# Attention, routed experts and MLP in one kernel: six-chunk routing segments, early weight loads, one block, and the decayed state on ScalarE

### What is the reference?

```python
# 1: linear attention with a decayed state
for t in range(S):
    y[:, :, t] = r_t @ (state + (u * k_t) outer v_t)
    state = w[:, None] * state + k_t outer v_t
x = y as (3072, 384)
# 2: routed experts; a token with a skip score <= 0 passes through
do_compute = x @ w_skip > 0
e = argmax(xc @ w_gate);  gate = softmax(xc @ w_gate)[e]
out[do_compute] = xc + gate * (relu(xc @ w1[e]) @ w2[e])
# 3: dense MLP
h = x @ w_in
out = (h * tanh(softplus(h))) @ w_out
```

### Which lines change?

The decayed state is made by ScalarE, in eight scaled copies of 64 partitions, where GpSimd made one multiplication with a table. Routing goes by segments of six chunks (one batch; the last batch by four and two), with a scan for the running counts, and all 24 chunks of x keep a place of their own on the chip. The two blocks become one, so that no barrier stands between them; the list is cut in a first part, made before the first tile, and a rest, made behind the first tile's x_low. w1 and w2 of expert 0 and weight pieces 0 and 1 are loaded during the attention, later pieces two tiles ahead, in place of within the tile. The second half of the last tile's `down` and `weigh` is moved behind the turned rows of the first MLP group. The first three chunks' loads are issued together, and loops over batches are written out on TensorE and SyncE.

```diff
-            def next_state(b, c):                       (GpSimd)
-                pool.wait_ge(sum_ready, carried(b, c))
-                pool.wait_ge(state_read, carried(b, c - 2))
-                nc.gpsimd.tensor_tensor(state[:, (c + 1) % 2, :, :, 0:D], state_sum[:], decay[:], ALU.mult).then_inc(state_ready, 1)
+            def next_state(b, c):                       (ScalarE, after finish(b, c - 1))
+                act.wait_ge(sum_ready, carried(b, c))
+                act.wait_ge(state_read, carried(b, c - 2))
+                for q in range(PAIRS):
+                    for g in range(2):
+                        depth = slice(g * SLOT, (g + 1) * SLOT)
+                        ins = nc.scalar.activation(state[depth, (c + 1) % 2, q, g, 0:D], state_sum[depth, q, g, :], ACT.Copy,
+                                                   scale=w_pow[depth, POW - 1, q:q + 1])
+                ins.then_inc(state_ready, 1)
...
-    SEG = NC // 2
-    SEGS = NT // SEG
+    LAST = (4, 2)
...
+                nc.vector.tensor_tensor_scan(upto[size][:].rearrange("p g n -> p (g n)"), fresh[size][:].rearrange("p g n -> p (g n)"),
+                                             counted[size][:].rearrange("p g n -> p (g n)"), 0.0, ALU.mult, ALU.add).then_inc(step, 1)
...
+                    if c == 2 and not first:
+                        number(main_route, b - 1, NC, (b - 1) * NC)
...
+                    if c == 1 and not first:
+                        dve.wait_ge(logits_ready, done((b - 1) * NC + NC - 1))
+                        choose(main_route, b - 1, 0, NC)
+                    if c == NC - 1 and last:
+                        dve.wait_ge(logits_ready, done(NT - NC + LAST[0] - 1))
+                        choose(main_route, B - 1, 0, LAST[0])
...
+                if i >= NC + 2:
+                    sort_rows(i - NC - 2, (i - NC - 2) // NC)
...
-            sp.wait_ge(dec_ready, done(NT - 1))
-            load_w1(sp, 0, 0)
+                    if (b, c) == (1, 3):
+                        load_w1(sp, 0, 0)
+                    if (b, c) == (2, 0):
+                        load_w2(sp, 0)
+                    if (b, c) == (2, 3):
+                        load_piece(sp, 0, 0)
+                    if (b, c) == (3, 0):
+                        load_piece(sp, 1, 1)
...
+                    if c == 3 and last:
+                        w1_to_high(act, 0, 0)
...
-                def load_piece(t):
-                    sp.wait_ge(both_high, now(t - 1))
+                def next_piece(t, par):
+                    sp.wait_ge(both_high, now(t))
                     sp.sem_inc(sp_go, 1)
+                    load_piece(sp, t + 2, par)
...
-                n_used = used(pe)                       (each engine, start of the second block)
+                attend_pe(pe)
...
                 up(E - 1, 1)
-                down(E - 1)
+                down(E - 1, 0)
...
                 turn_rows(0)
+                with pe.If(n_used < E + 1):
+                    down(E - 1, 1)
                 pe.wait_ge(both_split, PIECES)
```

More of the change, by code:

```diff
@@ L15 @@
-from contextlib import ExitStack, nullcontext
+from contextlib import ExitStack
 import numpy as np
@@ L79, in build @@
         sorted_rows = nc.dram_tensor("sorted_rows", ((G + 1) * REG, XW), F32, kind="Internal").ap()
-        both_hi = sb("both_hi", [P, 2, KT * F2], F32R)
+        PIECES = E
+        PW = KT * F2 // PIECES
+        scope[0] = ExitStack()
+        x_all = sb("x_all", [P, NT, XW])
+        k_dec = sb("k_dec", [P, 2, PAIRS, 2, SLOT])
+        state = sb("state", [P, 2, PAIRS, 2, SLOT])
+        scope[0].close()
+        scope[0] = whole
+        both_hi = sb("both_hi", [P, 2, KT * F2], F32R)
+        scope[0] = ExitStack()
+        sb("pieces_in", [P, 2 * PW])
+        turned_in = sb("turned_in", [P, RING, 2, PAIRS * P])
+        kT = sb("kT", [P, 2, PAIRS * P])
+        sb("pieces_out", [P, KT * F2 + 2 * PW - (2 * PW + (RING + 1) * 2 * PAIRS * P)])
+        att = sb("att", [P, 2, 2, PAIRS * P])
+        rT = sb("rT", [P, 3, PAIRS * P])
+        scope[0].close()
         scope[0] = ExitStack()
@@ L137, in build @@
         ids = sb("ids", [P, GT // P], I32)
[L139 to L160, removed]
+        list_steps = [0]
         n_e = sb("n_e", [P, E])
+        n_skipped = sb("n_skipped", [P, 1])
+        n_placed = sb("n_placed", [P, 1])
         count = sb("count", [P, TILES])
-        over = sb("over", [P, E, MORE])
         extra = sb("extra", [P, E])
@@ L181, in build @@
         n_early = sb("n_early", [P, 1])
+        scope[0] = whole.enter_context(ExitStack())
+        attention = scope[0]
+        x_tok = sb("x_tok", [P, 2, 2, XW])
+        w2_in = sb("w2_in", [P, FT, DM])
+        bonus = sb("bonus", [P, 2, H])
+        xT = sb("xT", [P, 2, DM])
+        gate_wide = sb("gate_wide", [P, KT, P])
+        logits = sb("logits", [P, NC, G])
+        top = sb("top", [P, NC])
+        below = sb("below", [P, NC, E])
+        expd = sb("expd", [P, NC, E])
+        total = sb("total", [P, NC])
+        pref = sb("pref", [P, NC, G])
+        best = sb("best", [P, NC])
+        chosen = sb("chosen", [P, NC, G])
+        ranks = sb("ranks", [P, NC, G])
+        sizes = (NC,) + LAST
+        fresh = {n: sb(f"fresh{n}", [P, G, n + 1]) for n in sizes}
+        counted = {n: sb(f"counted{n}", [P, G, n + 1]) for n in sizes}
+        upto = {n: sb(f"upto{n}", [P, G, n + 1]) for n in sizes}
+        place = sb("place", [P, NC, G])
+        slot_f = sb("slot_f", [P, NC])
+        slot_i = sb("slot_i", [P, NT], I32)
         SEQS = 2
@@ L453, in turned, with rows, chunk @@
                              ).then_inc(turned_loaded[n], 16)
[L455 to L460, removed]
+            def rows(i, n):
+                sp.dma_start(rk_in[:, n].rearrange("p a m -> p (a m)"),
+                             rows_rk[i:i + 1].rearrange("i p a m -> (i p) (a m)")).then_inc(rows_loaded[n], 16)
+                sp.dma_start(v_in[:, n], rows_v[i:i + 1].rearrange("i p m -> (i p) m")).then_inc(rows_loaded[n], 16)
+            def chunk(b, c):
+                n = c % RING
+                i = b * NC + c
+                if i + 2 >= RING and i + 2 < NT:
+                    turned(i + 2, (c + 2) % RING)
+                if i >= RING:
                     if c != RING - 1:
                         sp.wait_ge(kd_ready, carried(b, c - RING) if c >= RING else carried(b - 1, c + NC - RING))
-                        sp.sem_inc(sp_go, 1)
                     sp.wait_ge(y_done, done(i - RING))
@@ L466, in batch @@
                     sp.wait_ge(rk_ready, done(i - RING))
[L467 to L476, removed]
+                    rows(i, n)
             def one_step(a, t, i):
@@ L496, in _ @@
             sp.dma_start(w_slot[:], w_slots).then_inc(slots_loaded, 16)
-            turned(0, 0)
-            turned(1, 1)
+            for i in range(RING):
+                turned(i, i)
+                rows(i, i)
             for s in tile_counts.values():
@@ L502, in _ @@
                 sp.sem_inc(s, U_LEAD)
[L503 to L507, removed]
-            sp.wait_ge(dec_ready, done(NT - 1))
-            load_w1(sp, 0, 0)
+            for b in range(B):
+                for c in range(NC):
+                    chunk(b, c)
+                    if b == 0 and 1 <= c <= 4:
+                        sp.wait_ge(zero_rows, 1)
+                        for e in range((c - 1) * E // 4, c * E // 4):
+                            sp.dma_start(sorted_rows[(e + 1) * REG:(e + 1) * REG + TT, :].rearrange("(h p) n -> p h n", p=P),
+                                         y_tok[:]).then_inc(tails_cleared, 16)
+                    if (b, c) == (1, 3):
[6 more added lines that the diff above has]
+                        load_piece(sp, 1, 1)
             redoing = unsafe(sp)
-            for n in range(2):
-                sp.wait_ge(x_stored[n], 16 * NT // 2)
+            sp.wait_ge(x_stored, 16 * NT)
             with sp.If(redoing):
@@ L523, in _, with attend_pool @@
                 all_steps(sp, one_step)
[L524 to L529, removed]
+                with sp.Fori(0, NT) as i:
+                    sp.dma_start(x_all[:, bass.ds(i, 1), 0:DM].rearrange("p i n -> p (i n)"), x_rows[bass.ds(i * P, P), :]
+                                 ).then_inc(redo_loaded, 16)
+                sp.wait_ge(redo_stored, 16 * NT)
             for t in range(2):
                 x_tile(sp, t, t, (t + 1) * REG)
-        @block.gpsimd
-        def _(pool):
+            sp.wait_ge(list_step, 2)
+        def attend_pool(pool):
             nc.gpsimd.memset(ident[:], 0.0).then_inc(pool_consts, 1)
@@ L605, in _ @@
             iota(e_desc[:], [[-1, E]], E, 0)
[L606 to L631, removed]
+            for n in sizes:
+                nc.gpsimd.memset(fresh[n][:], 1.0).then_inc(route_consts, 1)
+            pool.wait_ge(route_consts, 4 + len(sizes))
+            for n in sizes:
```

(126 more changed lines are left out.)

506 lines of the change are left out of this document (223 added, 283 removed).

### What did one profiled run look like?

One profiled execution on the slowest core, in us unless ns is written; L12 is line 12 of the kernel. 1 busy time (PEld: TensorE's weight loads), 2 busy tenths in 40 slices (PEclk: granted clock), 3 DMA queues, 4 the chain that ended last, 5 costly groups with the idle time before them and its releaser, 6 DMA issues.

```text
span 792.2 us, 12306 instructions
## 1 busy us (share of the span) xinstructions
PE 711.1 (90%) x4436; PEld 660.4 (83%) x4436; DVE 552.8 (70%) x651; ACT 423.9 (54%) x614; POOL 219.4 (28%) x187
## 2 busy tenths in 40 slices
PE   4998998862999899868799999999999999999993
PEld 4988888862999889866689898998999899899983
DVE  6799898955677777552677776667776667777682
ACT  2333344340665555334686656677665667756650
POOL 5678787752042222240000030030012003001101
PEclk9999999995999999999899999999999999999997
DMA  7966666435766666511001011010101101000001
GB/s 242 308 224 211 208 209 210 154 131 183 280 234 235 231 233 234 175 52 46 1 0 41 1 41 40 0 40 0 40 0 39 40 0 40 0 1 11 31 0 41
DMA packets 36806, 83.29 MB, mean 105 GB/s; under 512 B 4074, under 2 KB 19580, under 8 KB 36770
## 3 DMA queue, kind: packets, MB, share of 16 engines
q1 hardware_dynamic: 31728, 70.85, 26.1%
q0 software_dynamic: 4096, 11.77, 3.9%
q10 hardware_dynamic: 946, 0.21, 0.2%
HBM read 67.89 MB, written 15.79 MB: 106 GB/s over the span
## 4 chain that ended last, share of the span: by engine, by line
PE 53%; DVE 9%; DMA 6%; ACT 4%; issue 3%; SPq 1%; POOL 0%; ACTq 0%; POOLq 0%; DVEq 0%
PE ps_h L1707 8%; PE ps_h L1709 8%; PE ps_h L1708 8%; DMA both_raw<-in_w_pieces 6%; DVE w_lo L1520 5%; PE ps_out L1724 4%; PE ps_out L1723 4%; PE ps_out L1725 4%; PE ps_x L1723 2%; PE ps_x L1725 2%; PE ps_x L1724 2%; PE ps_xb L1723 2%; PE ps_xb L1725 2%; PE ps_xb L1724 2%; PE ps_h L1698 1%
## 5 line engine op out<-in xcount | busy, mean ns | idle before, releaser
L1393 POOL DMA_INDIRECT out_rows<-res,ids x24 | 40.2, 1675 | 389.1 <-ACT res L1468 383.6
L1474 ACT ACTIVATE h<-ps_h 128x512 f32<-128x512 f32 x96 | 56.7, 599 | 122.3 <-PE ps_h L1709 100.7
L1707 PE MATMUL ps_h<-x_hi,both_hi 128*128 128x512 f32 x288 | 112.4, 390 | 2.6 <-issue 1.8
L1709 PE MATMUL ps_h<-x_hi,both_lo 128*128 128x512 f32 x288 | 112.3, 390 | 0.0
L1708 PE MATMUL ps_h<-x_lo,both_hi 128*128 128x512 f32 x288 | 112.1, 389 | 0.0
L1606 DVE SCALAR_TENSOR_TENSOR n<-e 128x2048 f32<-128x2048 f32 x24 | 55.0, 2292 | 45.6 <-ACT e L1478 45.6
L999 ACT ACTIVATE v_bonus<-v_in,bonus 128x48 f32<-128x48 f32 x192 | 45.9, 321 | 74.5 <-DVE bonus L717 68.3
L1602 DVE TENSOR_SCALAR e<-h 128x2048 f32<-128x2048 f32 x24 | 29.7, 1239 | 77.7 <-ACT h L1474 77.7
L1707 PEld LDWEIGHTS ps_h<-x_hi,both_hi 128*128 128x128 f32 x288 | 54.0, 188 | 13.6 <-issue 3.2
L1709 PEld LDWEIGHTS ps_h<-x_hi,both_lo 128*128 128x128 f32 x288 | 54.0, 188 | 11.6
L1708 PEld LDWEIGHTS ps_h<-x_lo,both_hi 128*128 128x128 f32 x288 | 54.1, 188 | 10.6
(11 more groups left out here) (210 smaller groups left out, 1866.9 us busy)
## 6 DMA issues: line engine op xcount, KB each, us to landing
turned_in<-in_turned_rk SPq DMA_DIRECT2D x24, 512.0 KB, 3.8
w_raw<-in_moe_w SPq DMA_DIRECT2D x8, 1536.0 KB, 11.0
w_in<-in_moe_w SPq DMA_DIRECT2D x8, 1536.0 KB, 6.4
rk_in<-in_rows_rk SPq DMA_DIRECT2D x24, 384.0 KB, 4.3
v_in<-in_rows_v SPq DMA_DIRECT2D x24, 256.0 KB, 4.7
both_raw<-in_w_pieces SPq DMA_DIRECT2D x8, 768.0 KB, 8.0
x<-sorted_rows SPq DMA_DIRECT2D x6, 772.0 KB, 4.5
sorted_rows<-y_tok SPq DMA_DIRECT2D x8, 386.0 KB, 8.8
```

The costliest lines, as they stand in the source:

```text
L1474: nc.scalar.activation(h2[:, q % 2, f, :], ps_h2[f][:], ACT.Copy).then_inc(h2_ready[f], 1)
L1707: nc.tensor.matmul(ps_h2[f][:], win_hi[:, j, cols], x2_hi[:, j, :], start=(j == 0), stop=False)
L1709: mm = nc.tensor.matmul(ps_h2[f][:], win_lo[:, j, cols], x2_hi[:, j, :], start=False, stop=(j == KT - 1))
```

### How fast was the old version?

| | before |
|---|---|
| time, median of 3 | 794.9 us |
| the profiled execution's own time | 794.0 us |
| its span | 792.2 us |
| TensorE (PE) busy | 711.1 us, 90% |
| VectorE (DVE) busy | 552.8 us, 70% |
| ScalarE (ACT) busy | 423.9 us, 54% |
| GpSimd (POOL) busy | 219.4 us, 28% |
| chain that ended last, share of `both_raw<-in_w_pieces` | 6% |
| granted TensorE clock, 174 to 194 us | 0.56 |
| DMA busy share, 40 to 140 us | 0.61 to 0.65 |

### Faster or slower?

New time over old: 0.9532, so faster.

| | before | after |
|---|---|---|
| time, median of 4 runs on the same chip | 796.02 us (793.35 to 800.13) | 759.67 us (757.07 to 759.96) |
| ratio after / before | | 0.9532, interval 0.9484 to 0.958 |
| the profiled execution's own time, its span | 794.0, 792.2 us | 759.47, 757.7 us |
| TensorE's last matmul of the attention ends | 174.3 us | 158.0 us |
| first x tile turned on TensorE | 190.3 us | 172.4 us |

The change saves 36 us by the medians and 34.5 us by the two spans. From milestone to milestone the span gives up 16.3 us in the attention, 1.6 us at the handoff, 16.4 us in the expert stage and 0.2 us in the dense MLP.

A forecast was written before the change was run, and what follows sets the result against it. TensorE was taken to bound the attention stage, at some 5.9 us a chunk. The terms 4 + 4 + 11 + 2 + 1 = 22 us, nine tenths of it expected, gave about 775 us, range 766 to 787.

The forecast's parts named there:

- the moved half of `down`: End of the expert stage: the last half of down, moved behind the turned rows, fills about 2 us of idle time.
- the named risk: Attention's carried loop: ScalarE's copies add 1.9 us to each of 20 chunks, early loads crowd; about 811 us; chance slower 0.04.
- the attention's term: Attention: state on ScalarE and fewer routing segments cut TensorE's waits for late kT; 4 us gained, less for loads sharing queues.
- the state's move: Attention: decayed state moved to ScalarE frees 1.3 us of GpSimd per carried chunk; no separate gain given.
- the fewer routing passes: Attention: five routing segments in place of eight remove some waits; no separate gain given.
- handoff: Between attention and expert stage, TensorE idle 16.0 us: short last segment, list mostly moved behind, w1 and w2 already there; 4 us.
- expert stage with all that was put to it: Expert stage: pieces two tiles ahead 11 us, moved half of `down` 2 us, shorter half-speed stretches 1 us.
- half-speed stretches: Matmuls at half speed after waits such as those for h_lo and w_lo may shrink too, some 1 us.

### Why the forecast gain was too small

**What was right, and what failed.** The forecast was 775 us, a gain of 20; the kernel went from 796.0 to 759.7 us, a gain of 36 (34.5 in the spans of the profiled executions). The mechanisms named came about, but for the moved half of `down`, and the named risk did not. The step that failed is the attention's term: 4 us were forecast, 16.3 measured, 12.8 of them behind the start. It also put the state's move first and the fewer routing passes last, and the runs show the reverse. The other terms nearly cancel: handoff 4 forecast and 1.6 measured, expert stage with all that was put to it 14 and 16.4, dense MLP 0 and 0.2 (433.5 and 433.3 us long).

**The main cause: two parts of about equal worth.** They are fewer routing passes during the attention (five in place of eight), and weight pieces fetched two tiles ahead in the expert stage. With three-chunk segments put back alone, the changed kernel took 780.9 us in place of 759.7, and with the state on GpSimd in both, 785.1 in place of 766.7: 21 and 18 us. These are more than the attention gained, so they show the cause and not its share (see what stays open). With the pieces fetched within their tile again it took 778.2 us: 18.5. The third part, the state on ScalarE, is worth less: 7.0 us when undone with six-chunk segments, 4 with three, and 5.4 by the medians (4 by the ratio of 0.9949) when it alone was put into the kernel before, 792.5 against 797.9; there the ratio's interval goes from 0.9906 to 0.9992.

**Why the attention's term was too small.** It was read off TensorE's named wait for kT, 9.1 us, of which something under half was to go. First, more of the waiting went: the wait for kT fell by 7.0 us, to 2.1, and those for the chosen experts and the logits from 4.1 to 2.1; in all TensorE's idle time fell by 8.5 us. Second, it left out what a wait does to the matmuls behind it. Before, a wait of 2.17 us for kT is followed by ps_kv products of 2.07 us in place of 1.16, and the granted clock is 0.66 from 73 to 78 us and 1.00 from 66 to 71. Half and full rate are the engine's levels of 1.2 and 2.4 GHz. So the chunk behind that routing pass took 9.7 us for 5.9, and of the 3.8 us more only 2.17 were idle time and so in a list of waits. Over the attention such slow matmuls were worth some 3.0 us, and the matmuls of the three passes that are gone 1.3. The Trainium skill, "TensorE: Matmul & The Clock Gate", section "HAM oscillation — how this bites in real kernels", tells of a kernel in which waits for a DMA bring the products behind them to half clock. The trace agrees in kind, with 2.07 us for 1.16, though its wait of 2.17 us is shorter than those of that kernel. Third, 3.5 us lie at the start: before's matmuls ran at half rate to about 25 us, after's to about 17, and the first chunk's gate product began at 28.5 and 25.0 us. This is luck as far as the record shows: with the state on GpSimd that product began at 28.5, 28.3, 24.4 and 24.4 us in four kernels, and with three-chunk segments alone at 27.6, behind matmuls that had run as in the kernel after up to 16.7 us. Without these 3.5 us the time would be, by estimate, 763 us and still below the forecast's 766 to 787.

**Why fewer passes remove the waits.** A pass is a chain of some fifteen small VectorE steps that stand ahead of the next kT. There are 129 such instructions of 36.1 us before, 71 of 18.2 us after, and a step over six chunks costs hardly more than one over three: the mean of all steps is 280 ns before and 256 after, and that of the one that finds the best expert 180 and 198. Some of them stretch, beside GpSimd's work where the timeline was read: in the kernel with both parts undone one step over three columns took 1.58 us in one pass and 0.17 in another, and the kT behind it came 4.28 us late. kT itself takes 0.68 us when undisturbed and up to 1.49 beside GpSimd's work, and averages 1.27 us in the kernel before, 0.99 after. The Trainium skill, "SBUF — State Buffer", section "SBUF: two separate sides", says that the port pair that VectorE and GpSimd share is held by one of them for a whole instruction while the other is blocked; of VectorE's operations it names those with two inputs and those in a two-port mode. The stretched kT, which has two inputs, agrees; in which mode the three-column step ran, no run here shows.

**The expert stage.** The reading was right: the piece was fetched within the tile that splits it, and h_lo and w_lo came late. TensorE's waits of 13.6 us for these two fell to 0.9, and with the pieces alone put back they were 15.0. These waits were worth 12.7 us, where 11 had been put down. TensorE's busy time fell as well, by 3.6 us for the same 1022 matmul records, where 1 us had been put down for half-speed stretches. The 2 us for the moved half of `down` did not come: the idle time about the first group's turned rows fell only from 2.3 to 1.9 us, and what ended the 1.9 the profile doesn't name.

**The handoff.** Forecast 4 us, measured 1.6, because the end of the list and the barrier, once gone, left the last scatter as what ends last. That scatter took 3.96 us where the ones before it took 0.97: VectorE's split of w1, 3.36 us long, begins 0.25 us ahead of it. With the split held back behind the scatter it took 0.97 us, the x tiles were fetched 2.95 us earlier, and TensorE's wait fell from 14.4 to 12.7 us (756.9 us in all, an interval that overlaps the changed kernel's). The kernel before had the same delay, a scatter of 3.07 us beside the same split, but there the list ended later still, and the forecast passed over it. The same section of the Trainium skill's page "SBUF — State Buffer" says that GpSimd can't write the descriptors of its own DMA while VectorE runs an operation in a two-port mode, and further down that an operation on two tensors has no such mode and did not stall a DMA in a test. Here the trace differs: the split is a subtraction of two tensors, and the scatter beside it took 3.96 us against 0.97; the measurement decides.

**The rival that did not come.** ScalarE's copies were to lengthen each of twenty carried chunks by 1.9 us, 38 in all. They took more than estimated, 2.75 us for the eight, and ScalarE's busy time in the attention rose from 61 to 111 us of 138, but TensorE waited for the state once, 1.2 us. The early loads did no harm either: two kernels of three-chunk segments with the loads moved behind the attention took 783.1 and 786.9 us, against 780.9 and 785.1 with early loads.

**What stays open.** With both attention parts undone in the changed kernel, the attention ended at 182.4 us, 8 us later than in the kernel before, and 12 us longer if counted from the first gate product. So "three-chunk segments" in the changed kernel are worse than those of the kernel before, and the 21 us can't be read as the exact share of this part in the 16.3. The runs with the loads moved behind the attention rule the early loads out. VectorE's routing steps average 349 ns in the kernel with both parts undone, against 280 before, so they meet GpSimd's work otherwise, but no run isolates that. Nor does any run undo the loops written out or the first loads issued together by themselves; the kernel with both parts undone has them and is slower in the attention. Why the full rate begins at about 17 us in seven traces and at about 25 in three is open too.

### What carries over to other kernels?

Price a wait of TensorE not by its idle time alone: compare the matmuls behind it with the same ones elsewhere, and add what they take longer: behind the wait of 2.17 us this was another 1.7 us, and over the attention some 3 us with 8.5 of idle time. A chain of small VectorE steps ahead of a product that TensorE needs is best run over as many tiles at once as its users allow, since its cost is by the step and each step can be held up. When a barrier is removed, look up what ends just before it, and what the work moved into the gap (here a large VectorE split beside a GpSimd scatter) does to that.

### What was not expected of the hardware?

- Matmuls behind a wait of 2.17 us took 2.07 us for 1.16 (granted clock 0.66 from 73 to 78 us); behind one of 4.28 us the clock was 0.57 for about 4 us, and then 1.00 again.
- At the start of the kernel before, matmuls took double (2.08 us for 1.16 at 20.94 us) although the granted clock of 17 to 25 us reads 1.00: there the durations tell it, and the clock's column doesn't.
- A GpSimd-issued indirect scatter went from 0.97 to 3.96 us beside one VectorE subtraction of 3.36 us over two fp32 inputs.
- A VectorE step over 128x3 values took 1.58 us in one pass, where it ended with a GpSimd pass beside it, and 0.17 in another, in the same kernel.
- The same matmuls, started at the same times up to 16.71 us, reached the full rate at about 17 us in one kernel's trace and at about 25 in another's.
- ScalarE's 64x48 scaled copy takes 332 ns, no less than the 321 ns of its 128x48 one; eight of the first take 2.75 us from start to end, eight of the second 1.91.
